# Token softmax in parts, and turns in the idle time of layer 2

### Which function is being tuned?

```python
def _moe_ref(x, phi, w1, w2):          # x: 1536 x 512, phi: 512 x 32
    logits = x @ phi
    d = np.exp(logits - logits.max(0, keepdims=True))    # softmax over the tokens
    d /= d.sum(0, keepdims=True) + 1e-09
    slot_input = (d.T @ x).reshape(8, 4, 512)
    for e in range(8):
        h = np.maximum(slot_input[e] @ w1[e], 0.0)       # layer 1, 512 x 1024
        slot_out[e] = h @ w2[e]                          # layer 2, 1024 x 512
    c = np.exp(logits - logits.max(1, keepdims=True))    # softmax over the slots
    c /= c.sum(1, keepdims=True) + 1e-09
    return c @ slot_out.reshape(32, 512)
# then h = x @ w_in; g = h - tanh(h); return g @ w_out
```

### What was edited?

The maximum over tokens takes the first nine token tiles while the last output tile is being made, so that after it only three tiles and that result are reduced; `lsum` and `lg` are made one tensor for this. The shift is read from the accumulator bank, and shift and exp run in two parts (4 and 8 tiles), each of which releases matmuls. The probabilities of unit 94 are turned in `b01` instead of `ptp`; the logits of the last three tiles are made tile by tile, and the last output tile is turned in another bank. In layer 2, eight turns stand ahead of each of the last five weight halves. The slot outputs are copied in two parts.

```diff
+        def turned(u):
+            return b01 if u == UNIT_ALL - 2 else ptp
+        def tile_back(n):
+            return mb[:, 0:P] if n < OUT_ALL - 1 else b23[:, 512:512 + P]
...
-            act.wait_ge(m_dve, 6)
-            act.activation(dd[:, :, :], dd[:, :, :], ACT.Exp).then_inc(m_act, 1)
+            for n, (t0, t1) in enumerate(((0, 4), (4, TOK))):
+                act.wait_ge(d_shift, n + 1)
+                act.activation(dd[:, t0:t1, :], dd[:, t0:t1, :], ACT.Exp).then_inc(d_exp, 1)
...
             for w in range(UNIT_ALL + 4):
                 step(w)
+                if w == UNIT_ALL + 1:
+                    dve.wait_ge(lg_joined, joined_before[2 * PAIRS - 1])
+                    dve.tensor_reduce(logits[:, TOK, :], lsum[:, 0:TOK - LT, :].rearrange("p t s -> p s t"), AX.X,
+                                      ALU.max).then_inc(early_max, 1)
...
-            mlink(dve.tensor_reduce(small[:, 0:SLOTS], lsum[:, :, :].rearrange("p t s -> p s t"), AX.X, ALU.max))
+            mlink(dve.tensor_reduce(small[:, 0:SLOTS], logits[:, TOK - LT:TOK + 1, :].rearrange("p t s -> p s t"), AX.X,
+                                    ALU.max))
...
-            mlink(dve.tensor_copy(small[:, 96:128], b01[:, 512:512 + SLOTS]))
-            mlink(dve.tensor_tensor(dd[:, :, :], lsum[:, :, :],
-                                    small[:, 96:128].unsqueeze(1).to_broadcast([P, TOK, SLOTS]), ALU.subtract))
+            for t0, t1 in ((0, 4), (4, TOK)):
+                dve.tensor_tensor(dd[:, t0:t1, :], lsum[:, t0:t1, :],
+                                  b01[:, 512:512 + SLOTS].unsqueeze(1).to_broadcast([P, t1 - t0, SLOTS]),
+                                  ALU.subtract).then_inc(d_shift, 1)
...
-            dve.tensor_copy(so[:, :], b23[:, 512:1024]).then_inc(so_ready, 1)
+            for c in (0, 256):
+                dve.tensor_copy(so[:, c:c + 256], b23[:, 512 + c:768 + c]).then_inc(so_ready, 1)
...
-                    if u:
+                    if 0 < u < UNIT_ALL - 2:
                         pe.wait_ge((pt_a, pt_b)[a], u)
+                    elif u == UNIT_ALL - 1:
+                        pe.wait_ge((pt_a, pt_b)[a], u - 1)
...
-                if n % LT == LT - 1:
-                    for tt in range(LT):
-                        pe.matmul(mb[:, P + tt * 2 * SLOTS:P + (tt + 1) * 2 * SLOTS], xt[:, tt],
+                if n >= OUT_ALL - LT:
+                    tiles = (n % LT,)
+                else:
+                    tiles = range(LT) if n % LT == LT - 1 else ()
...
-                pe.transpose(mb[:, 0:P], xt[:, n % LT], ident[:, :]).then_inc(x_written, 1)
+                pe.transpose(tile_back(n), xt[:, n % LT], ident[:, :]).then_inc(x_written, 1)
...
-            pe.wait_ge(m_act, 1)
             for r in range(TOK // 4):
+                if r < 2:
+                    pe.wait_ge(d_exp, r + 1)
...
                         pe.wait_ge(cst_ready, CHUNKS)
+                    if m >= 27:
+                        keep_warm(8)
                     held = loaded(m)
```

More of the change, by code:

```diff
@@ L84, in bucket_attention_soft_moe_tanh_ffn @@
     x = sb("x", [P, PAIRS * TILES * P])
-    lsum = sb("lsum", [P, TOK, SLOTS])
-    region_lg = at[0]
-    lg = sb("lg", [P, 2, 2, LT, SLOTS])
+    region_lg = at[0] + 4 * TOK * SLOTS
+    logits = sb("logits", [P, TOK + 4 * LT, SLOTS])
+    lsum = logits[:, 0:TOK]
+    lg = logits[:, TOK:TOK + 4 * LT].rearrange("p (a h t) s -> p a h t s", a=2, h=2)
     sit = sb("sit", [P, KT, SLOTS])
@@ L200, in bucket_attention_soft_moe_tanh_ffn @@
             sem("x_written"), sem("x_stored"))
-        lg_stored, lg_joined = sem("logits_stored"), sem("logits_joined")
+        lg_made, lg_stored, lg_joined = sem("logits_made"), sem("logits_stored"), sem("logits_joined")
         hm_zeroed = sem("hm_zeroed")
         m_pe, m_dve, m_act = sem("moe_pe"), sem("moe_dve"), sem("moe_act")
+        early_max, d_shift, d_exp = sem("early_max"), sem("dispatch_shifted"), sem("dispatch_exp")
         si_done, sit_ready = sem("slot_in_done"), sem("slot_in_ready")
@@ L486, in copy_pt @@
                 act.wait_ge(pt_written, 2 * u + 1)
-                act.activation(pt[:, n % 2, h, 0:PT_A], ptp[:, 0:PT_A], ACT.Copy).then_inc(pt_a, 1)
+                act.activation(pt[:, n % 2, h, 0:PT_A], turned(u)[:, 0:PT_A], ACT.Copy).then_inc(pt_a, 1)
             def copy_ot(n):
@@ L664, in denominators @@
                 dve.wait_ge(exp_done, 2 * n + 2)
+                if n == OUT_ALL - 1:
+                    dve.wait_ge(rinv_done, n)
                 total = 8 + 2 * (n % 2)
@@ L674, in keep_output @@
                 p, t = divmod(n, TILES)
-                dve.wait_ge(x_written, n + 1)
                 dve.wait_ge(rinv_done, n + 1)
+                if n < OUT_ALL - 1:
+                    dve.wait_ge(x_written, n + 1)
+                else:
+                    dve.wait_ge(lg_made, 1)
                 if n % LT == LT - 1:
@@ L687, in keep_output @@
                         ALU.mult).then_inc(lg_stored, 1)
+                if n == OUT_ALL - 1:
+                    dve.wait_ge(x_written, n + 1)
                 dve.tensor_tensor(x[:, n * P:(n + 1) * P].rearrange("p (h d) -> p h d", h=2),
-                                  mb[:, 0:P].rearrange("p (h d) -> p h d", h=2),
+                                  tile_back(n).rearrange("p (h d) -> p h d", h=2),
                                   rv[:, n % 12, :].unsqueeze(2).to_broadcast([P, 2, D]), ALU.mult).then_inc(x_stored, 1)
@@ L708, in copy_pt @@
                 dve.wait_ge(pt_written, 2 * u + 2)
-                dve.tensor_copy(pt[:, n % 2, h, PT_A:S], ptp[:, PT_A:S]).then_inc(pt_b, 1)
+                dve.tensor_copy(pt[:, n % 2, h, PT_A:S], turned(u)[:, PT_A:S]).then_inc(pt_b, 1)
             def step(w):
@@ L754, in _ @@
             mlink(dve.tensor_tensor(last, last, lg[:, 1, 1], ALU.add))
-            mlink(dve.tensor_reduce(small[:, 0:SLOTS], lsum[:, :, :].rearrange("p t s -> p s t"), AX.X, ALU.max))
+            dve.wait_ge(early_max, 1)
+            mlink(dve.tensor_reduce(small[:, 0:SLOTS], logits[:, TOK - LT:TOK + 1, :].rearrange("p t s -> p s t"), AX.X,
+                                    ALU.max))
             dve.wait_ge(m_pe, 1)
@@ L760, in _ @@
             dve.wait_ge(m_pe, 2)
-            mlink(dve.tensor_copy(small[:, 96:128], b01[:, 512:512 + SLOTS]))
-            mlink(dve.tensor_tensor(dd[:, :, :], lsum[:, :, :],
-                                    small[:, 96:128].unsqueeze(1).to_broadcast([P, TOK, SLOTS]), ALU.subtract))
-            dve.wait_ge(m_act, 1)
+            for t0, t1 in ((0, 4), (4, TOK)):
+                dve.tensor_tensor(dd[:, t0:t1, :], lsum[:, t0:t1, :],
+                                  b01[:, 512:512 + SLOTS].unsqueeze(1).to_broadcast([P, t1 - t0, SLOTS]),
+                                  ALU.subtract).then_inc(d_shift, 1)
+            dve.wait_ge(d_exp, 2)
             mlink(dve.tensor_reduce(small[:, 128:160], dd[:, :, :].rearrange("p t s -> p s t"), AX.X, ALU.add))
@@ L932, in turn_probs @@
                 for a, tiles in enumerate((range(4), range(4, TILES))):
-                    if u:
+                    if 0 < u < UNIT_ALL - 2:
                         pe.wait_ge((pt_a, pt_b)[a], u)
+                    elif u == UNIT_ALL - 1:
+                        pe.wait_ge((pt_a, pt_b)[a], u - 1)
                     for t in tiles:
-                        ins = pe.transpose(ptp[:, t * P:(t + 1) * P], probs[:, h, t * P:(t + 1) * P], ident[:, :])
+                        ins = pe.transpose(turned(u)[:, t * P:(t + 1) * P], probs[:, h, t * P:(t + 1) * P], ident[:, :])
                     ins.then_inc(pt_written, 1)
@@ L962, in turn_output @@
                     pe.wait_ge(c_phi, 16)
-                if n % LT == LT - 1:
-                    for tt in range(LT):
-                        pe.matmul(mb[:, P + tt * 2 * SLOTS:P + (tt + 1) * 2 * SLOTS], xt[:, tt],
+                if n >= OUT_ALL - LT:
+                    tiles = (n % LT,)
+                else:
+                    tiles = range(LT) if n % LT == LT - 1 else ()
+                if tiles:
+                    for tt in tiles:
+                        ins = pe.matmul(mb[:, P + tt * 2 * SLOTS:P + (tt + 1) * 2 * SLOTS], xt[:, tt],
                                   phi8[:, p, :, :].rearrange("p h s -> p (h s)"), start=True, stop=True)
-                pe.transpose(mb[:, 0:P], xt[:, n % LT], ident[:, :]).then_inc(x_written, 1)
+                    if n == OUT_ALL - 1:
+                        ins.then_inc(lg_made, 1)
+                pe.transpose(tile_back(n), xt[:, n % LT], ident[:, :]).then_inc(x_written, 1)
             bits_before = [2 + sum(1 for w in range(2 * n + 4) if bits_step(w)) for n in range(OUT_ALL)]
@@ L1027, in _ @@
             ins.then_inc(si_done, 1)
-            pe.wait_ge(m_dve, 7)
+            pe.wait_ge(m_dve, 5)
             pe.matmul(b01[:, 512 + 64:512 + 64 + SLOTS], ones[:, :], small[:, 128:160], start=True, stop=True).then_inc(m_pe, 1)
             keep_warm(4)
```

(4 more changed lines are left out.)

### Where does the old version spend its time?

One profiled execution on the slowest core, in us unless ns is written; L12 is line 12 of the kernel. 1 busy time (PEld: TensorE's weight loads), 2 busy tenths in 40 slices (PEclk: granted clock), 3 DMA queues, 4 the chain that ended last, 5 costly groups with the idle time before them and its releaser, 6 DMA issues.

```text
span 467.8 us, 9761 instructions
## 1 busy us (share of the span) xinstructions
PE 451.3 (96%) x3511; PEld 360.6 (77%) x3511; DVE 341.2 (73%) x776; ACT 352.7 (75%) x675; POOL 161.7 (35%) x230
## 2 busy tenths in 40 slices
PE   8999999999999999999998999589999999999996
PEld 6888888898887988988997433065788888888885
DVE  2877677677677678677674468059999899979991
ACT  6787888878878788788773154058999999989961
POOL 3252451624506336054000010014554455535430
PEclk9999999999999999999999999898999999999999
DMA  8228237183281641713907999950000200020002
GB/s 292 81 53 322 79 87 297 41 284 126 67 321 36 235 172 45 256 38 105 380 3 310 379 415 422 420 212 0 2 0 1 90 2 1 0 91 0 3 0 90
DMA packets 17471, 67.37 MB, mean 144 GB/s; under 512 B 2704, under 2 KB 4624, under 8 KB 12304
## 3 DMA queue, kind: packets, MB, share of 16 engines
q1 hardware_dynamic: 17200, 66.60, 39.3%
q10 hardware_dynamic: 224, 0.16, 0.1%
HBM read 58.09 MB, written 3.15 MB: 131 GB/s over the span
## 4 chain that ended last, share of the span: by engine, by line
PE 92%; DMA 4%; DVE 2%; ACT 1%; issue 1%; POOL 0%; DVEq 0%; ACTq 0%; POOLq 0%
PE b L951 15%; PE b L936 13%; PE b L1125 9%; PE b L1126 9%; PE b L1127 9%; PE b L925 9%; PE b L926 7%; DMA ring_b<-in_w 4%; PE b L1050 3%; PE b L908 3%; PE b L987 2%; PE b L965 2%; PE b L1112 2%; PE b L1007 1%; PE b L967 1%; PE b L1151 1%
## 5 line engine op out<-in xcount | busy, mean ns | idle before, releaser
L697 DVE TENSOR_REDUCE st<-b 128x1 f32<-128x768 f32 x96 | 91.5, 953 | 57.8 <-PE b L926 57.8
L433 POOL TENSOR_TENSOR uu<-uu,sq 128x256 f32<-128x256 f32 x94 | 70.4, 771 | 110.7 <-ACT uu L568 110.7
L476 ACT ACTIVATE probs<-b,st 128x768 f32<-128x768 f32 x96 | 94.9, 988 | 11.1 <-DVE st L700 7.9
L487 ACT ACTIVATE pt<-b 128x512 f32<-128x512 f32 x96 | 56.8, 592 | 36.1 <-PE b L936 36.1
L936 PE MATMUL b<-const,probs 128*128 128x128 f32 x576 | 78.8, 273 | 0.5 <-ACT pt L487 0.5
L1125 PE MATMUL b<-woh,gh 128*128 128x512 f32 x192 | 75.9, 395 | 0.0
L1126 PE MATMUL b<-wol,gh 128*128 128x512 f32 x192 | 75.5, 393 | 0.0
L925 PE MATMUL b<-qk 96*128 96x384 f32 x192 | 74.2, 387 | 0.3 <-ACT probs L476 0.3
L936 PEld LDWEIGHTS b<-const,probs 128*128 128x128 f32 x576 | 66.5, 141 | 6.2 <-issue 0.9
L394 POOL TENSOR_TENSOR qk<-raw,qk 64x256 fp32r<-64x256 f32 x48 | 33.7, 724 | 100.4 <-ACT qk L446 100.4
L926 PE MATMUL b<-qk 128*128 128x384 f32 x192 | 65.3, 340 | 0.0
(11 more groups left out here) (130 smaller groups left out, 779.1 us busy)
## 6 DMA issues: line engine op xcount, KB each, us to landing
ring<-in_w SPq DMA_DIRECT2D x16, 1024.0 KB, 9.2
ring_b<-in_w SPq DMA_DIRECT2D x13, 1024.0 KB, 10.1
raw<-in_k SPq DMA_DIRECT2D x16, 384.0 KB, 3.9
raw<-in_q SPq DMA_DIRECT2D x16, 384.0 KB, 4.5
wo_raw<-in_w_out SPq DMA_DIRECT2D x4, 1024.0 KB, 8.0
win<-in_w_in SPq DMA_DIRECT2D x4, 1024.0 KB, 16.8
ring_x<-in_w SPq DMA_DIRECT2D x3, 1024.0 KB, 10.0
out_tiles<-ost SPq DMA_DIRECT2D x12, 256.0 KB, 2.8
```

The lines of the kernel that those rows point to most:

```text
L433: ins = pool.tensor_tensor(uu[:, r, cols], uu[:, r, cols], sq[:, r, cols], ALU.mult)
L476: act.activation(probs[:, h].rearrange("p (a n) -> p a n", a=2), score[h][:, :].rearrange("p (a n) -> p a n", a=2)[:, :, 0:HALF], ACT.Exp, ...
L487: act.activation(pt[:, n % 2, h, 0:PT_A], ptp[:, 0:PT_A], ACT.Copy).then_inc(pt_a, 1)
L697: dve.tensor_reduce(neg, score[h][:, :].rearrange("p (a n) -> p a n", a=2)[:, :, 0:HALF], AX.XY, ALU.max, negate=True).then_inc(max_done, 1)
```

### What were the times without the change?

| | before |
|---|---|
| median of 3 runs | 466.32 us (466.24 to 467.76) |
| profiled execution, its own time | 469.63 us |
| span of that execution | 467.8 us |
| PE, DVE, ACT, POOL busy | 96%, 73%, 75%, 35% of the span |
| last scores of attention end | 246.75 us |
| last product with v ends | 253.30 us |
| slot inputs (L1025) | 259.57 to 262.35 us |
| layer 1 begins | 264.60 us |
| layer 2 waits for weights | 292.74 to 302.70 us |
| first columns of the last block (L1135) begin | 307.60 us |

### What happened to the run time?

New time over old: 0.9963, so close to no change.

The changed kernel took 466.15 us, median of 20 runs (464.72 to 468.12); the kernel before took 467.59 us, median of 20 runs (466.24 to 471.11). The ratio is 0.9963 with a 95% interval of 0.9945 to 0.998: by the ratio 1.7 us faster, with an interval from 0.9 to 2.6 us (the two medians as they stand differ by 1.4 us). The 466.32 us of before that the prediction started from was the median of three runs only. The forecast was 463.3 us and 2.9 us to be gained.

What follows compares the result with a forecast made beforehand. The prediction took the token softmax's chain of small steps, then the weight loads, as the bounds. Its terms 1.2 + 0.9 + 0.3 + 0.5 = 2.9 us took 466.32 us to 463.3 us, range 461.6 to 465.0.

Steps and rivals of the forecast that it cites:

- The clock in layer 2: Layer 2: eight turns between loads hold the clock, 0.9 us less on the last half, 0.3 us on following turns.
- The copy of the slot outputs in two parts: Layer 2 and after: copying the slot outputs in two parts saves 0.5 us.
- The token softmax: Between attention and experts: some 2.7 us saved on DVE and ACT, only 1.3 us counted at the slot inputs.
- the unchanged fillers: Token softmax: twenty turns of 2.35 us and twelve of 1.53 us hide part of the saving.
- The earlier turn of unit 94: Token softmax: turning unit 94 earlier into another bank should save about 0.85 us.
- the one from there to the loads: Weight loads: issue 1.3 us earlier closes most stream dips; last weight half lands about 1.2 us earlier.
- The rival in the forecast: Layer 2: turns only delay each half, clock falls longer in first products; 467.9 us, slower by over 0.3% given 0.03.

### Why was the prediction wrong?

The main cause of the measured outcome is the eight turns put into the idle time of layer 2. Alone in the kernel before, they took it to 466.17 us, a ratio of 0.9966 (0.9945 to 0.9988), which is 1.6 us, while the whole change gives 0.9963 (0.9945 to 0.998), 1.7 us. They hold TensorE's clock through the waits for the last weight halves. In all five traces of kernels with the turns the last half takes 1.06 or 1.07 us and the clock is 1.00 there; in all three traces without them the clock falls to half in this stretch. The mean granted clock over all executions is 0.990 before and 0.998 after.

Step by step, as it was forecast:

- **The clock in layer 2: forecast 1.2 us (0.9 on the last half, 0.3 behind it), seen 1.2 us on average, but the match is luck.** The forecast read "half clock on the last half" off one trace as if each execution had it. A second trace of the kernel before has its half clock at 297 to 301 us, over the waits, and the last half at full speed: it pays nothing. From the last half to the first columns the kernel before took 4.90 us in one trace and 3.52 in the other; with the turns alone it was 3.51. With the turns taken out of the changed kernel it was 5.59 against 3.24. So the saving was 1.4, 0.0 and 2.35 us in the three traces. In the first trace of the kernel before two waits passed at full clock and the clock fell in the third:

```profile
295.24 1.07 PE L1089 MATMUL b<-ring_b,hm 128*32 128x512 f32 x8 [1.43 <-DMA ring_b<-in_w]
297.72 1.06 PE L1089 MATMUL b<-ring_b,hm 128*32 128x512 f32 x8 [1.42 <-DMA ring_b<-in_w]
300.21 1.93 PE L1089 MATMUL b<-ring_b,hm 128*32 128x512 f32 x8 [1.43 <-DMA ring_b<-in_w]
```

The Trainium skill ("TensorE: Matmul & The Clock Gate", section "HAM oscillation — how this bites in real kernels") describes a like pattern, in which the wait for a load behind a short burst of matmuls sends the clock back to half and the next burst starts cold, there in every round. The traces without the turns agree that a burst behind a wait can run at half clock, as the 1.93 us for eight instructions shows, but here it is not every one.
- **The copy of the slot outputs in two parts: forecast 0.5 us, measured 0.27** (3.51 us with the turns alone, 3.24 in every trace that has the turns and the copy in parts).
- **The token softmax: forecast 1.3 us at the slot inputs, measured 1.0** (12.82 to 11.84 us after the last scores). That the unchanged fillers would eat much of the rest was right: with 6 fillers less at each of the two places the slot inputs came another 1.1 us sooner. The earlier turn of unit 94 was mis-sized: the last product with v begins 4.60 us after the last scores instead of 5.02, 0.4 us and not 0.85.
- **The step that failed is the one from there to the loads: "An issue 1.3 us earlier closes most of the dips, and the last weight half lands about 1.2 us earlier."** Where fillers pushed the token softmax of the changed kernel back by 1.0 us, to just where it was before, the kernel took 466.00 us, and beside it the changed kernel took 465.99. The last half came 55.18 us after the last scores with that late softmax. Over all traces but that of the kernel with fewer fillers it came 54.75 to 55.95 us after them with the late softmax (four traces, mean 55.28) and at 55.12, 55.22 and 53.94 us with the early one (mean 54.76): 0.5 us sooner on average, less than the 1.2 us by which traces of one program differ. Nor were the dips closed by the earlier issue as such: from 262 to 268 us the stream ran at 351 to 367 GB/s in the four traces with the late softmax, and at 336, 324 and 415 with the early one. Where there was no dip the last half did come sooner (415 GB/s and 53.94 us), but it was there in two of three.

In the place of the 1.2 us of that term the runs show 0.0 us by time and 0.5 us by the traces, and neither is clear of the scatter. The forecast gain was 2.9 us; without this term its own sum is 1.2 + 0.5 = 1.7 us, and 1.5 with the copy as measured. Both are inside the measured 0.9 to 2.6.

The other part of the miss is the point it was subtracted from: 466.32 us was the median of three runs, and 20 runs gave 467.59. By ratio the forecast was 0.9935 (463.3 / 466.32), below the interval's lower end of 0.9945, so the base is not the whole of the miss. (466.32 - 2.9 is 463.4; the forecast wrote 463.3.)

The rival in the forecast, that the turns would not hold the clock but stand in the way of each half, did not come about. In all five traces with the turns the last half still waits 0.38 or 0.39 us for its load behind them. Some earlier halves begin right behind their turns without a wait, but TensorE has caught up with the loads by the last two halves, so the turns cost nothing at the end.

What stays open: what decides whether the load stream dips. The changed kernel and the one without the turns are the same up to layer 2 and issue the loads into x 14.68 and 14.69 us after the last scores, yet one stream ran at 336 GB/s and the other at 415. So the 412 GB/s and the last half at 53.74 us of the kernel with fewer fillers, which is one trace, do not show that another 1.1 us of earlier issue closed the dip. That kernel took 464.69 us, ratio 0.9924 (0.99 to 0.9949), 1.8 us less than the changed kernel by the ratios. At equal clock the difference is smaller: the executions with a mean clock of 1.000 lay on average 2.3 us (five) and 2.9 us (three) below the median of the kernel before for the changed kernel, and 3.15 us (six) with fewer fillers. An estimate from these is 0.2 to 0.9 us with the earlier softmax, and the rest with the clock, which was 1.000 in eight of 32 executions of the changed kernel and in all six with fewer fillers. Why fewer fillers should go with a steadier clock stays open.

Nor is it settled by time what everything but the turns is worth: without them the changed kernel stood at 0.9978 (0.9957 to 1.0), anything from nothing to 2.0 us. And no run separates the clock in layer 2 from a clock that falls in the first products of the last block, which costs 1.0 us where it happens. Two of the three traces without the turns have it, and two of the five with them: too few to say whether the turns change that as well.

### What carries over to other kernels?

A wait for loads in a row of short matmul bursts can cost twice, and the second price, the clock behind it, depends on where it falls: 0.0 to 2.35 us here. Fillers that are shorter than the wait took that price away and cost nothing. When a chain between fillers is made shorter, make the fillers shorter too, or it ends where they end (1.1 us here). Loads that are issued 1.0 us earlier need not land earlier: here the landing scattered by 1.2 us by itself. A stall seen in one trace is a sample: take a second trace of the same kernel, and a base of more than three runs, before a term of one microsecond goes into a sum.

### What did the runs show of the hardware?

Three things, each seen in programs that do the same work up to that point.

The start: the second row of 18 warm-up turns took 2.27 or 2.28 us in three traces and 3.41 to 4.05 us in the other five, although the granted clock reads 1.00 in both. The first scores then begin at 9.0 to 9.2 us or at 10.9 to 11.5 us, and the last scores end at 245.6 to 245.8 or at 246.7 to 247.4 us. Of the difference between two executions 0.9 to 1.8 us is made there. Timeline and one window of the kernel after, then of the kernel before; in the same microsecond the one has 12 matmuls and the other 5, both at a granted clock of 1.00:

```profile
6.20 2.27 PE L1021 MATMUL b<-x 128*128 128x128 f32 x18
...
7.00:8.00 1.00, 1.00 (x12) 1.00 (x11) 0.92 (x4) 0.92 (x2) 0.14 (x1) 1.00 1.03 415
```

```profile
6.80 3.45 PE L987 MATMUL b<-x 128*128 128x128 f32 x18
...
7.00:8.00 1.00, 1.00 (x5) 1.00 (x6) 0.96 (x2) 0.34 (x1) 0.20 (x1) 1.00 1.04 409
```

The first products of the last block: in four of the eight traces, with and without the turns in layer 2, the clock falls to 0.50 for about 3 us, shortly after an idle time of TensorE of 1.5 us, and in the other four it does not, behind the same idle time. Windows of the kernel before, once more, and of the one with the turns alone:

```profile
315.00:318.00 3.00, 3.00 (x9) 2.37 (x8) 2.88 (x5) 2.82 (x6) 1.90 (x3) 0.55 0.00 0
```

```profile
315.00:318.00 3.00, 2.72 (x16) 1.19 (x14) 2.81 (x6) 2.55 (x5) 2.22 (x3) 1.00 0.03 5
```

It costs 1.0 us: 160.2 to 160.3 us from the first columns to the end with it, 159.1 to 159.3 without. The traced changed kernel had it once and missed it once.

The load stream: the same loads brought the last half 54.75 and 55.95 us after the last scores in two executions of one program, and 53.94 us in one of two programs that are the same up to layer 2, 55.12 in the other.
